# Rotated q and k: eight SBUF-to-SBUF transfers per tensor and row in place of a store to DRAM and a load back

## The diff under test

The scratch tensors `q_cols` and `k_cols` are gone. The rotated tiles get the layout (3 slices, 2 parts, 128 steps) in place of (2 parts, 384), and eight transfers, one per head, write each row of `qt` and `kt` straight from them: 16 source partitions of 3 KB to 96 partitions of 512 B each. They stand in SyncE's list where the stores stood, and wait there for what the loads waited for. The rotation of a row waits for the transfers of the row before it to have landed (it waited for their store). The components of a head come in another order on the partitions, so `load_ends` takes six transfers per unit in place of two. Cut to its core:

```diff
-        "load_a": -22, ..., "store_q_a": -3, "load_qt_a": -1, "store_k_a": -2, "load_kt_a": 2,
-        "store_q_b": 2, "load_qt_b": 8, "store_k_b": 8, "load_kt_b": 9, ...
+        "load_a": -22, ..., "shift_q_a": -3, "shift_k_a": -2, "shift_q_b": 2, "shift_k_b": 8, ...
     # unit 0
-        "store_q_a": -27, "load_qt_a": -24, "store_k_a": -26, "load_kt_a": -24,
-        "store_q_b": -24, "load_qt_b": -23, "store_k_b": -24, "load_kt_b": -20, ...
+        "shift_q_a": -27, "shift_k_a": -26, "shift_q_b": -24, "shift_k_b": -24, ...
     # unit 1
-        "store_q_a": -15, "load_qt_a": -6, "store_k_a": -7, "load_kt_a": -5,
-        "store_q_b": 1, "load_qt_b": 5, "store_k_b": 2, "load_kt_b": 5, ...
+        "shift_q_a": -15, "shift_k_a": -7, "shift_q_b": 1, "shift_k_b": 2, ...
-        qp = sb("qp", [P, 2, W], f32, s1)
-        kp = sb("kp", [P, 2, W], f32, s1)
+        qp = sb("qp", [P, KJ, 2, P], f32, s1)
+        kp = sb("kp", [P, KJ, 2, P], f32, s1)
-            def store_q(n):
-                sp.wait_ge(qpd, n + 1)
-                sp.dma_start(q_cols[n].rearrange("z (p t) -> p z t", t=P),
-                             q_turned(n).rearrange("p z (j t) -> p (z j) t", t=P)).then_inc(s_q[n % 2], 16)
-            def load_qt(n):
-                sp.wait_ge(s_q[n % 2], 16 * (n // 2 + 1))
-                if n >= 2:
-                    filled(sp, "y", n - 2)
-                sp.dma_start(qt[:, n % 2, :, :].rearrange("d h t -> d (h t)"),
-                             q_cols[n].rearrange("z (d x) -> (z d) x", d=DD)).then_inc(l_qt[n % 2], 16)
+            def heads(t):
+                return t.rearrange("p j z t -> p (j z t)")
+            def shift_q(n):
+                sp.wait_ge(qpd, n + 1)
+                if n >= 2:
+                    filled(sp, "y", n - 2)
+                for h in range(H):
+                    sp.dma_start(qt[:, n % 2, h, :], heads(q_turned(n))[h:P:H, :]).then_inc(l_qt[n % 2], 16)
     # store_k, load_kt -> shift_k in the same way
     # load_ends(u)
-                    sp.wait_ge(l_end, 32 * u)
-                for z in range(2):
-                    sp.dma_start(halves[z * D:(z + 1) * D, ...], end_cols[u]...).then_inc(l_end, 16)
+                    sp.wait_ge(l_end, 2 * KJ * 16 * u)
+                for j in range(KJ):
+                    for z in range(2):
+                        sp.dma_start(halves[2 * j + z:D2:2 * KJ, ...], end_cols[u, :, j, :]...).then_inc(l_end, 16)
     # rotate_k(n) on VectorE; rotate_q in the same way
                 if n > PAIR:
-                    dve.wait_ge(s_k[(n - 1) % 2], 16 * ((n - 1) // 2 + 1))
+                    dve.wait_ge(l_kt[(n - 1) % 2], 16 * H * ((n - 1) // 2 + 1))
-                tt(dst[:, 0, :], g.kd[:, e, :], g.cs[:, e, :], ALU.mult)
-                tt(dst[:, 1, :], g.kd[:, e, :], g.sn[:, e, :], ALU.mult).then_inc(kpd, 1)
+                tt(dst[:, :, 0, :], by_slice(g.kd[:, e, :]), by_slice(g.cs[:, e, :]), ALU.mult)
+                tt(dst[:, :, 1, :], by_slice(g.kd[:, e, :]), by_slice(g.sn[:, e, :]), ALU.mult).then_inc(kpd, 1)
```

More of the change, by code:

```diff
@@ L61, in build @@
         "inc_a": 9, "inc_b": 15, "state_add_a": 9, "state_add_b": 15, "x_high_a": 8, "x_low_a": 8, "x_high_b": 12,
-        "x_low_b": 12, "load_a": -22, "load_q": -7, "load_k": -7, "load_v": 7, "store_q_a": -3, "load_qt_a": -1,
-        "store_k_a": -2, "load_kt_a": 2, "store_q_b": 2, "load_qt_b": 8, "store_k_b": 8, "load_kt_b": 9, "store_ends": -6,
+        "x_low_b": 12, "load_a": -22, "load_q": -7, "load_k": -7, "load_v": 7, "shift_q_a": -3,
+        "shift_k_a": -2, "shift_q_b": 2, "shift_k_b": 8, "store_ends": -6,
         "load_ends": -4, "tile": 13, "negative": -13, "small": -15,
@@ L73, in build @@
         "inc_a": 0, "inc_b": 3, "state_add_a": -1, "state_add_b": 6, "x_high_a": 0, "x_low_a": -1, "x_high_b": 4, "x_low_b": 6,
-        "load_a": -50, "load_q": -48, "load_k": -44, "load_v": -44, "store_q_a": -27, "load_qt_a": -24, "store_k_a": -26,
-        "load_kt_a": -24, "store_q_b": -24, "load_qt_b": -23, "store_k_b": -24, "load_kt_b": -20, "store_ends": -21,
+        "load_a": -50, "load_q": -48, "load_k": -44, "load_v": -44, "shift_q_a": -27, "shift_k_a": -26,
+        "shift_q_b": -24, "shift_k_b": -24, "store_ends": -21,
         "load_ends": -12, "tile": -2, "negative": -41, "small": -41,
@@ L91, in build @@
         "inc_a": 3, "inc_b": 11, "state_add_a": 3, "state_add_b": 11, "x_high_a": 3, "x_low_a": 3, "x_high_b": 11,
-        "x_low_b": 11, "load_a": -62, "load_q": -60, "load_k": -59, "load_v": -2, "store_q_a": -15, "load_qt_a": -6,
-        "store_k_a": -7, "load_kt_a": -5, "store_q_b": 1, "load_qt_b": 5, "store_k_b": 2, "load_kt_b": 5, "store_ends": -23,
+        "x_low_b": 11, "load_a": -62, "load_q": -60, "load_k": -59, "load_v": -2, "shift_q_a": -15,
+        "shift_k_a": -7, "shift_q_b": 1, "shift_k_b": 2, "store_ends": -23,
         "load_ends": -19, "tile": 14, "negative": -34, "small": -30,
@@ L121, in build @@
         x2_rows = nc.dram_tensor("x2_rows", (NT, P, KC, T), f32, kind="Internal").ap()
-        q_cols = nc.dram_tensor("q_cols", (NU * PAIR, 2 * KJ, P * P), f32, kind="Internal").ap()
-        k_cols = nc.dram_tensor("k_cols", (NU * PAIR, 2 * KJ, P * P), f32, kind="Internal").ap()
         end_cols = nc.dram_tensor("end_cols", (NU, PAIR, KJ, P * 2), f32, kind="Internal").ap()
@@ L133, in build @@
         t32 = sb("t32", [P, PAIR, W], f32, tmp)
-        qp2 = sb("qp2", [P, 2, W], f32, tmp)
+        qp2 = sb("qp2", [P, KJ, 2, P], f32, tmp)
         tmp.close()
@@ L141, in build @@
         sb("first_chunk_low", [P, KC, T], f32, tmp)
-        kp2 = sb("kp2", [P, 2, W], f32, tmp)
+        kp2 = sb("kp2", [P, KJ, 2, P], f32, tmp)
         tmp.close()
@@ L228, in build @@
         l_v = sem("v_loaded")
-        s_q = [sem("q_columns_stored0"), sem("q_columns_stored1")]
-        s_k = [sem("k_columns_stored0"), sem("k_columns_stored1")]
         s_end, l_end = sem("ends_stored"), sem("ends_loaded")
@@ L327, in q_turned @@
         def q_turned(n):
-            return qp2[:, :, :] if n == 1 else qp[:, :, :]
+            return qp2[:, :, :, :] if n == 1 else qp[:, :, :, :]
         def k_turned(n):
-            return kp2[:, :, :] if n == 1 else kp[:, :, :]
+            return kp2[:, :, :, :] if n == 1 else kp[:, :, :, :]
         def at(x, what):
@@ L454, in load_v, with shift_k @@
                 sp.dma_start(vv[:, :, :, :].rearrange("p b j d -> p b (j d)"), unit(v, u)).then_inc(l_v, 16)
-            def store_q(n):
+            def heads(t):
+                return t.rearrange("p j z t -> p (j z t)")
+            def shift_q(n):
                 sp.wait_ge(qpd, n + 1)
-                sp.dma_start(q_cols[n].rearrange("z (p t) -> p z t", t=P),
-                             q_turned(n).rearrange("p z (j t) -> p (z j) t", t=P)).then_inc(s_q[n % 2], 16)
[L461 to L464, removed]
-            def load_qt(n):
-                sp.wait_ge(s_q[n % 2], 16 * (n // 2 + 1))
                 if n >= 2:
                     filled(sp, "y", n - 2)
-                sp.dma_start(qt[:, n % 2, :, :].rearrange("d h t -> d (h t)"),
-                             q_cols[n].rearrange("z (d x) -> (z d) x", d=DD)).then_inc(l_qt[n % 2], 16)
-            def load_kt(n):
-                sp.wait_ge(s_k[n % 2], 16 * (n // 2 + 1))
+                for h in range(H):
+                    sp.dma_start(qt[:, n % 2, h, :], heads(q_turned(n))[h:P:H, :]).then_inc(l_qt[n % 2], 16)
+            def shift_k(n):
+                sp.wait_ge(kpd, n + 1)
                 if n >= 2:
@@ L478, in load_kt @@
                         filled(sp, "kr1", n - 2)
-                sp.dma_start(kt[:, n % 2, :, :].rearrange("d h t -> d (h t)"),
-                             k_cols[n].rearrange("z (d x) -> (z d) x", d=DD)).then_inc(l_kt[n % 2], 16)
+                for h in range(H):
+                    sp.dma_start(kt[:, n % 2, h, :], heads(k_turned(n))[h:P:H, :]).then_inc(l_kt[n % 2], 16)
             def store_ends(u):
@@ L492, in load_ends @@
                 if u >= 1:
-                    sp.wait_ge(l_end, 32 * u)
-                for z in range(2):
-                    sp.dma_start(halves[z * D:(z + 1) * D, c % 2, p * PAIR:(p + 1) * PAIR, :, :].rearrange("d b h f -> d b (h f)"),
-                                 end_cols[u].rearrange("e j (d x) -> (j d) e x", d=DD)).then_inc(l_end, 16)
+                    sp.wait_ge(l_end, 2 * KJ * 16 * u)
+                for j in range(KJ):
+                    for z in range(2):
+                        sp.dma_start(
+                            halves[2 * j + z:D2:2 * KJ, c % 2, p * PAIR:(p + 1) * PAIR, :, :].rearrange("d b h f -> d b (h f)"),
+                            end_cols[u, :, j, :].rearrange("e (d x) -> d e x", d=DD)).then_inc(l_end, 16)
             def store_x2(i):
@@ L518, in attention @@
                     load_v(at(x, "load_v"))
[L519 to L534, removed]
+                if now("shift_q_a"):
```

(31 more changed lines are left out.)

## The computation

```python
# q, k, v, a_re, a_im: (4 batches, 8 heads, 768 steps, 48), float32
mag = np.sqrt(a_re * a_re + a_im * a_im)
scale = np.minimum(mag, 0.999) / (mag + 1e-06)
a_re_n, a_im_n = (a_re * scale, a_im * scale)
for t in range(S):                                   # S_re, S_im: (B, H, 48, 48), zero at first
    ar, ai = (a_re_n[:, :, t, :, None], a_im_n[:, :, t, :, None])
    new_re = ar * S_re - ai * S_im
    new_im = ar * S_im + ai * S_re
    kv = np.einsum('bhd,bhe->bhde', k[:, :, t], v[:, :, t])
    S_re, S_im = (new_re + kv, new_im)
    y[:, :, t] = np.einsum('bhd,bhde->bhe', q[:, :, t], S_re)
# x = y as 3072 tokens x 384
h = x @ w_in                                         # 384 -> 2048
g = np.where(h > 0.0, h, np.exp(np.minimum(h, 0.0)) - 1.0)
x = g @ w_out                                        # 2048 -> 384
h = np.maximum(np.maximum(x @ w1, x @ w2), x @ w3)   # 384 -> 768
out = h @ w_out2                                     # 768 -> 384
```

## Baseline

| what | value |
|---|---|
| median of 3 runs (lowest, highest) | 900.9 us (900.48, 901.97) |
| span of the profiled execution | 898.3 us |
| TensorE matmul busy | 834.2 us, 93% |
| VectorE, ScalarE, GpSimd busy | 425.3, 488.2, 318.1 us |
| TensorE waits, in all | 36.2 us for the first `kt` transfer, 9.9 us for `sc` from VectorE, 7.0 us put down to "issue", about 7.6 us for the rest |
| the row transfers, 24 each, 384 KB, median from issue to landing | `q_cols<-qp` 2.8 us, `k_cols<-kp` 3.5 us, `qt<-q_cols` 4.2 us, `kt<-k_cols` 3.7 us |
| chain that ended last, by engine | PE 85%, issue 4%, ACT 4%, POOL 3%, DVE 3%, DMA 1% |

### Its profile

One profiled execution on the slowest core, in us unless ns is written; L12 is line 12 of the kernel. 1 busy time (PEld: TensorE's weight loads), 2 busy tenths in 40 slices (PEclk: granted clock), 3 DMA queues, 4 the chain that ended last, 5 costly groups with the idle time before them and its releaser, 6 DMA issues.

```text
span 898.3 us, 14185 instructions
## 1 busy us (share of the span) xinstructions
PE 834.2 (93%) x5584; PEld 712.9 (79%) x5584; DVE 425.3 (47%) x628; ACT 488.2 (54%) x731; POOL 318.1 (35%) x254
## 2 busy tenths in 40 slices
PE   0168989899999999999999999999999999999998
PEld 0158979888888888888888888888888888888886
DVE  6679795857475747574757422333112121202120
ACT  7778778586868686868686535643121121112111
POOL 1064643534343434343434323555122131313021
PEclk9998999999999999999999999999999999999999
DMA  7684353453435352534352533011010202000000
GB/s 301 167 220 127 94 177 92 144 159 111 140 93 161 108 144 90 165 104 134 100 168 66 161 119 147 0 49 75 13 59 0 71 1 71 0 36 1 24 13 35
DMA packets 70146, 88.43 MB, mean 98 GB/s; under 512 B 15296, under 2 KB 52672, under 8 KB 69568
## 3 DMA queue, kind: packets, MB, share of 16 engines
q1 hardware_dynamic: 70080, 87.53, 31.8%
HBM read 59.13 MB, written 28.39 MB: 97 GB/s over the span
## 4 chain that ended last, share of the span: by engine, by line
PE 85%; issue 4%; ACT 4%; POOL 3%; DVE 3%; DMA 1%; SPq 0%; DVEq 0%; ACTq 0%; POOLq 0%
PE bank L1243 83%; ACT t L704 2%; POOL gl L593 1%; PE bank L1258 1%; DMA ai<-in_a_im 1%; DVE t L944 1%; POOL wol L593 1%; POOL t L590 1%; DVE t L947 1%; DVE sc L947 0%; ACT L707 0%; ACT cs L704 0%; ACT woh L704 0%; ACT sn L704 0%; ACT xh L704 0%
## 5 line engine op out<-in xcount | busy, mean ns | idle before, releaser
L593 POOL TENSOR_TENSOR gl<-ge,gh 128x512 fp32r<-128x512 f32 x96 | 131.5, 1373 | 246.1 <-ACT gh L704 246.1
L947 DVE TENSOR_TENSOR hm<-bank,hm 128x512 f32<-128x512 f32 x72 | 49.8, 692 | 225.0 <-PE bank L1243 223.2
L1243 PE MATMUL bank<-gh,woh 128*128 128x512 f32 (+1 forms) x336 | 125.1, 372 | 1.2 <-POOL gl L593 1.2
L1243 PE MATMUL bank<-xh,wah 128*128 128x512 f32 x324 | 126.0, 389 | 0.0
L1243 PE MATMUL bank<-xl,wah 128*128 128x512 f32 x324 | 126.0, 389 | 0.0
L1243 PE MATMUL bank<-xh,wal 128*128 128x512 f32 x324 | 126.0, 389 | 0.0
L1243 PE MATMUL bank<-xh,wih 128*128 128x512 f32 (+1 forms) x336 | 123.5, 368 | 2.6 <-DVE ge L944 1.3
L1243 PE MATMUL bank<-xh,wil 128*128 128x512 f32 (+1 forms) x336 | 121.2, 361 | 0.0
L1243 PE MATMUL bank<-xl,wih 128*128 128x512 f32 (+1 forms) x336 | 121.1, 361 | 0.0
L1243 PE MATMUL bank<-gl,woh 128*128 128x512 f32 (+1 forms) x336 | 121.0, 360 | 0.0
L1243 PE MATMUL bank<-gh,wol 128*128 128x512 f32 (+1 forms) x336 | 120.9, 360 | 0.0
(11 more groups left out here) (86 smaller groups left out, 1524.5 us busy)
## 6 DMA issues: line engine op xcount, KB each, us to landing
q_cols<-qp SPq DMA_DIRECT2D x24, 384.0 KB, 2.8
k_cols<-kp SPq DMA_DIRECT2D x24, 384.0 KB, 3.5
qt<-q_cols SPq DMA_DIRECT2D x24, 384.0 KB, 4.2
kt<-k_cols SPq DMA_DIRECT2D x24, 384.0 KB, 3.7
vv<-in_v SPq DMA_DIRECT2D x12, 448.0 KB, 5.3
qd<-in_q SPq DMA_DIRECT2D x12, 384.0 KB, 5.1
kd<-in_k SPq DMA_DIRECT2D x12, 384.0 KB, 6.3
x_rows<-x2s SPq DMA_DIRECT2D x6, 768.0 KB, 5.4
```

What stands on the lines that cost most here:

```text
L593: return nc.gpsimd.tensor_tensor(dst, whole, high.bitcast(f32), ALU.subtract)
L947: return nc.vector.tensor_tensor(dst, a, b, op)
L1243: return nc.tensor.matmul(dst, lhsT, rhs, start=start, stop=stop)
```

## Forecast, written ahead of the run

The prediction took SyncE's issue time at the start, before TensorE is saturated, as the bound: 6 to 9 us late, less 1 to 4 us absorbed or saved, about +5 us, giving 906 us with a range of 899 to 914.

## Timing with the edit

Run time went up by 2.6%.

The changed kernel takes 923.5 us (median of 4 runs, 922.9 to 926.3) against 900.7 us before: a ratio of 1.026, 95% interval 1.0247 to 1.0273, so 22.8 us slower. The forecast was 906 us with a range to 914.

A forecast was written before the change was run, and what follows sets the result against it.

The forecast's parts named there:

- What can move the end is the start.: Before TensorE is saturated, where SyncE is the scarce thing, a change can move the kernel's end time.
- the forecast put the row transfers off the path from 80 us on: With TensorE busy 110.78 of 120 us from 80 us, then all 200 to 400 us, row transfer changes hide behind matmuls.
- 8 x 0.4 = 3.2 us: SyncE's issue time to shift a row of one tensor by eight transfers, against 0.7 us before.
- For unit 0 that is hidden: At the start, the longer SyncE issue time for unit 0's row shifts was expected to cost nothing.
- put row 2's shift back by 2 to 3 us: Unit 0's backlog and four more `halves` loads per unit delay row 2's shift of q, issued at 58.53 us before.
- The gates were to land 6 to 9 us later: Unit 2's gates load, right behind row 2's q and k and issued from 59.90 us before, lands 6 to 9 us later.
- the forecast had 6.5 us for them: SyncE issue time for row 2's q and k shifts, where the two stores took 0.76 us.
- The rotation of the next k row was to wait for landed transfers: Engines run in order behind the gates and this rotation waits, so TensorE starves for part of it; no separate size.
- 1 to 4 us were to be absorbed or saved: Deduction from the 6 to 9 us gates delay, for what is absorbed or saved.
- The round trip through DRAM: Direct transfers avoid waiting for the store before the kt load, saving 1 to 2 us for the first scores behind.
- The forecast's +5 us: Net slowdown of the whole kernel: 6 to 9 us late, less 1 to 4 us absorbed or saved.

## Looking back

### Why the prediction failed: the right resource, priced too low, and its backlog called hidden

The main cause of the 22.8 us: SyncE issues all transfers in one ordered list, and a row of one tensor now takes it 5.1 us (eight issues of 0.64 us) in place of 0.7 us, so everything else in that list goes out late while TensorE is not yet ahead. With the new layout kept and only the eight transfers replaced by one store and one load the kernel took 902.3 us; with the way through DRAM and the bytes of before but each store issued in six pieces it took 907.4 us. With six direct transfers in place of eight and the list in another order it took 900.1 us, as before, so the direct transfers and the rotation's wait for their landing need not cost anything by themselves.

- "What can move the end is the start." Mostly right. A fixed run of 149 matmuls began at 179.99 us before and at 201.62 us after, so all but 1.3 us was lost by then. The scores of row 2, the first row of unit 1, began 10.1 us late, and those of row 3 18.2 us late. But "the start" was drawn too short: the forecast put the row transfers off the path from 80 us on. With the first four rows through DRAM and only the later twenty by eight transfers the kernel still took 909.2 us, 7 us over the 902.3 us of all rows through DRAM. In it three shifts in a row, 15.6 us, stood ahead of v's load of unit 2, and TensorE waited 3.95 us for v. Moving that load one place up gave 901.8 us.
- Eight issues were to take about 8 x 0.4 = 3.2 us. This term was mis-sized first: it measured 5.1 us. The price came from issues of other shapes (0.38 us for a row's store, 0.48 us for a load of `halves`). The new ones, 16 partitions of 3 KB to 96 of 512 B, took 0.64 us each, and so did six from 128 partitions to 16; stores of 128 partitions x 512 B took 0.45 us. The Trainium skill ("DMA: Bandwidth & Descriptors", section "Issuing engines are not separate DMA queues") calls issue time usually small relative to the DMA itself. Here one issue is 0.64 us against 2.0 us to landing, and the eight of a row, one after another, are 5.1 us, so the measurement decides. The Trainium skill ("DMA: Bandwidth & Descriptors", section "Rules for kernel authors") says to coalesce small transfers, since below 64 KB one pays mostly overhead. The trace agrees: a piece of 48 KB took 2.0 us to land, while a row's load from DRAM, with eight times the bytes (384 KB), took 3.7 to 4.2 us.
- "For unit 0 that is hidden", and its backlog and four more loads of `halves` were to put row 2's shift back by 2 to 3 us. This step failed too: it was 7.7 us (66.23 us in place of 58.53 us). Unit 0's four shifts kept SyncE from 27.2 to 47.6 us. The rows themselves cost TensorE nothing in the end (its first scores began 2.7 us late, and by 47 us it was level with before). But the store of the ends stood behind them, went out at 47.64 us in place of 37.3 us, and ScalarE waited 10.5 us for it, which the forecast had nowhere. ScalarE then evicted `kr` late, TensorE waited 8.2 us for that, and VectorE, behind both, began the rotation of q of row 2 at 65.2 us in place of 57.5 us. With the four rows of units 0 and 1 alone back through DRAM (909.2 us) 14.3 of the 22.8 us came back.
- The gates were to land 6 to 9 us later. They were issued at 77.43 us in place of 59.90 us, 17.5 us later: two shifts of row 2, 11.2 us in place of the stores' 1.4 us (the forecast had 6.5 us for them), on top of the 7.7 us by which the row itself was late.
- The rotation of the next k row was to wait for landed transfers. Right, and it cost a wait of 8.6 us; with the ends stored and the gates loaded sooner it grew to 13.3 us.
- Of the delay 1 to 4 us were to be absorbed or saved. Nothing of it shows. The round trip through DRAM is gone, but from the first issue of row 2's q to its first scores it was 12.6 us (66.23 to 78.85 us) where it had been 10.3 us (58.53 to 68.78 us), longer and not 1 to 2 us shorter; two shifts in a row took 10.2 us of issues even when they started on time. TensorE's idle time grew by 16.1 us, and its work became 6.8 us longer. After 7.0 us of idle its granted clock was 0.55 from 78 to 83 us, near the lower of its two levels (1.2 of 2.4 GHz), and sixteen score matmuls took 3.75 us; the next sixteen, from 100.4 us, took 1.95 us. Before, the clock fell as well (0.51 from 68 to 73 us, after 4.6 us of idle) but was 1.00 from 80 to 140 us; now, after 4.4 us more of idle, it was 0.50 from 90 to 95 us, and the mean from 80 to 200 us was 0.92 in place of 0.99.

The forecast's +5 us was about a quarter of the outcome: a price per issue 1.6 times too low, and four consumers of one late list (the store of the ends, the gates, the rows with the rotation behind them, and v), of which it left out the first and the last. Taking away one wait at a time gave back less than that wait: storing the ends sooner saved 3.4 us of a 10.5 us wait, loading the gates sooner 0.9 us of a 9.6 us wait, both 5.1 us, since the engines then waited for the next item of the same list. The cut in issues (six and not eight, which also leaves `halves` its two loads: 911.0 us) and another order of the list together gave back everything: 903.8 us with three moves (ends stored sooner, gates loaded sooner, the first loads of `halves` behind row 2), 900.5 us with k of row 2 also ahead of q, 900.1 us with v's load also sooner. The same three moves gave the kernel before nothing (901.7 us). With eight issues and all the moves the kernel took 909.3 us. How the 8.6 us over the kernel before divide between rows and the loads of `halves` ahead of v is open.

### What to carry to other kernels

Before a transfer is split into many, multiply by the issue time of that very shape, and then read the issuing engine's list onward: each transfer behind it goes out later by that much or more (the gates here by 17.5 us), also those that have nothing to do with the change, and a single-buffered store can hold an engine as much as a late load. A backlog that starts in a hidden stretch is not hidden if its list goes on into one that isn't. When several waits come from one late list, removing one only shows the next; cut the list (fewer issues), or put what others wait for first, and do not move issues to an engine whose work TensorE needs at each tile (1034.3 us here).

### What the runs showed of the hardware that was not expected

- One issue of the same instruction took from 0.33 to 0.60 us by its shape (medians, without the gap to the next): 0.33 us for a row's load to 96 partitions of 4 KB, 0.56 us for the same bytes with the DRAM side in another order, 0.43 us for a store of 128 x 512 B, 0.38 us for a load of `halves` to 48 partitions and 0.59 us to 16, 0.60 us from SBUF to SBUF between 16 and 96 partitions. What in the shape decides was not settled.
- 48 KB moved between partitions of SBUF landed in 2.0 us from issue, 64 KB in 2.6 us, less than the 5.1 us in which eight and the 3.8 us in which six are issued: the issues set the pace of a row, and not the transfers.
- An issue from ScalarE's queue took about as long as one from SyncE's (0.62 and 0.60 us, medians), and ScalarE's own instructions behind it stood still for it.
